# Summing the first values ahead of the transposes in the first step of each pair of heads

### Which function is being tuned?

```python
scores = scale * np.matmul(q, k.transpose(0, 1, 3, 2))
x = (psi_rel / psi_i)[..., None]
h = np.maximum(x @ w1 + b1, 0.0)
bias = h @ w2
scores = scores + bias.transpose(2, 0, 1)[None, :, :, :]
scores = scores - np.max(scores, axis=-1, keepdims=True)
attn = np.exp(scores)
attn = attn / (np.sum(attn, axis=-1, keepdims=True) + 1e-09)
out = np.matmul(attn, v)
...
gate = 1.0 / (1.0 + np.exp(-(x @ w_gate)))
val = x @ w_val
return (gate * val @ w_out).astype(np.float32)
```

### What does the change do?

In step 0 of each pair TensorE now issues the value products ahead of the transposes, as it did in step 1 already. In step 0 ScalarE makes the exponentials of both heads ahead of move a; it made one ahead and one behind. The other steps are as they were.

```diff
+        VALUES_FIRST = (0, 1)
...
-                if m != R:
-                    for u, place in units[:1]:
-                        exponentials(s, u, place)
+
+                ahead = len(units) if m == 0 else 0 if m == R else 1
+                for u, place in units[:ahead]:
+                    exponentials(s, u, place)
                 if 0 <= s - LAG < STEPS:
                     move_a(s - LAG)
-                for u, place in units if m == R else units[1:]:
+                for u, place in units[ahead:]:
                     exponentials(s, u, place)
...
-                if m == 1 and pair >= 1:
+                if m in VALUES_FIRST and pair >= 1:
                     values(pair - 1, *VALUE_SLOTS[m])
                 if 0 <= c < STEPS and c % SPP == R:
                     transpose_r(c)
                 elif 0 <= c < STEPS:
                     transpose_b(c)
                     transpose_a(c)
-                if m in (0, 2, 3) and pair >= 1:
+                if m in VALUE_SLOTS and m not in VALUES_FIRST and pair >= 1:
                     values(pair - 1, *VALUE_SLOTS[m])
```

### What does the profiler show before the change?

One profiled execution on the slowest core, in us unless ns is written; L12 is line 12 of the kernel. 1 busy time (PEld: TensorE's weight loads), 2 busy tenths in 40 slices (PEclk: granted clock), 3 DMA queues, 4 the chain that ended last, 5 costly groups with the idle time before them and its releaser, 6 DMA issues.

```text
span 747.1 us, 14203 instructions
## 1 busy us (share of the span) xinstructions
PE 721.5 (97%) x4944; PEld 587.7 (79%) x4944; DVE 508.5 (68%) x1066; ACT 456.6 (61%) x923; POOL 359.0 (48%) x482
## 2 busy tenths in 40 slices
PE   7778999999999999999999999999999999999998
PEld 4336666667766666679889998999899899989996
DVE  6996777777777777757932878585078768715841
ACT  6997777777777677667624753574267437515720
POOL 0002554555469898876645545453056265504500
PEclk9999999999999999999999999999999999999999
DMA  5886133222273222115310132221012421201001
GB/s 160 212 207 160 48 86 98 66 74 67 73 222 102 67 67 73 33 49 153 133 57 29 57 118 108 80 63 57 0 58 85 141 85 58 85 0 54 32 13 72
DMA packets 56598, 63.64 MB, mean 85 GB/s; under 512 B 22096, under 2 KB 47824, under 8 KB 56528
## 3 DMA queue, kind: packets, MB, share of 16 engines
q1 hardware_dynamic: 56096, 62.65, 28.6%
q10 hardware_dynamic: 432, 0.09, 0.1%
HBM read 42.67 MB, written 9.44 MB: 70 GB/s over the span
## 4 chain that ended last, share of the span: by engine, by line
PE 78%; DVE 9%; POOL 6%; issue 3%; ACT 3%; ACTq 0%; DVEq 0%; POOLq 0%
PE f_ps L1290 20%; PE z_ps L1235 19%; PE y_ps L1235 10%; PE v_ps L1197 9%; DVE feats L886 6%; PE so_ps L1143 5%; PE x_ps L1235 5%; PE ty_ps L1154 3%; PE tx_ps L1164 3%; POOL probs L551 2%; ACT probs L723 2%; PE so_ps L1138 1%; PE tx_ps L1177 1%; POOL xc L616 1%; PE tx_ps L1167 1%
## 5 line engine op out<-in xcount | busy, mean ns | idle before, releaser
L551 POOL TENSOR_SCALAR probs<-probs,recip 128x512 f32<-128x512 f32 x144 | 99.0, 699 | 146.7 <-DVE recip L931 146.7
L1235 PE MATMUL z_ps<-xc,wc 128*128 128x384 f32 x864 | 165.5, 336 | 0.6 <-DVE wc L964 0.5
L1235 PEld LDWEIGHTS z_ps<-xc,wc 128*128 128x128 f32 x864 | 150.6, 188 | 4.6 <-ACT keep L750 1.7
L723 ACT ACTIVATE probs<-neg_scores,neg_max 128x576 f32<-128x576 f32 x144 | 110.9, 770 | 62.8 <-DVE neg_max L911 62.8
L911 DVE CUSTOM_DVE_ANT_0 neg_scores<-so_ps,bias 128x576 f32<-128x576 f32 x128 | 91.9, 755 | 5.5 <-PE so_ps L1126 3.2
L578 POOL TENSOR_TENSOR wc<-t_raw,wc 128x512 fp32r<-128x512 f32 x37 | 48.9, 1322 | 87.7 <-ACT wc L742 87.6
L1235 PE MATMUL y_ps<-xc,wc 128*128 128x384 f32 x432 | 86.6, 334 | 0.5 <-DVE sig L980 0.5
L1290 PE MATMUL f_ps<-wo_h,h_h 128*128 128x512 f32 x216 | 84.4, 391 | 0.7 <-issue 0.7
L750 ACT ACTIVATE keep<-z_ps 128x384 f32<-128x384 f32 x108 | 52.9, 490 | 52.2 <-PE z_ps L1235 51.5
L1290 PE MATMUL f_ps<-wo_h,h_l 128*128 128x512 f32 x216 | 84.4, 391 | 0.0
L1290 PE MATMUL f_ps<-wo_l,h_h 128*128 128x512 f32 x216 | 84.2, 390 | 0.0
(11 more groups left out here) (112 smaller groups left out, 1439.6 us busy)
## 6 DMA issues: line engine op xcount, KB each, us to landing
qk_whole<-in_qk SPq DMA_DIRECT2D x16, 608.0 KB, 4.5
w_stage<-in_w_gate SPq DMA_DIRECT2D x18, 512.0 KB, 3.6
w_stage<-in_w_val SPq DMA_DIRECT2D x18, 512.0 KB, 3.6
bias<-bias_rows SPq DMA_DIRECT2D x12, 576.0 KB, 5.2
out<-out_sb SPq DMA_DIRECT2D x18, 256.0 KB, 2.0
v_main<-in_v SPq DMA_DIRECT2D x32, 128.0 KB, 2.3
x_whole<-attn_transposed SPq DMA_DIRECT2D x9, 384.0 KB, 6.1
wo_whole<-in_w_out SPq DMA_DIRECT2D x6, 512.0 KB, 4.7
```

Of the source, the lines that this page charges most:

```text
L551: nc.gpsimd.tensor_scalar(row, row, recip[:, stat(s, place)], 1.0, ALU.mult, ALU.mult).then_inc(normed, 1)
L723: nc.scalar.activation(probs[s % RING][:, place, :], neg_scores[:, shift_place(s, place), :], ACT.Exp, bias=neg_max[:, stat(s, place)], sc ...
L1235: last = nc.tensor.matmul(quad_ps[bank][n % 2][:, 0:CH], wc[:, n % 2, wl, W_PARTS.index(wp), t, :], xc[:, X_PARTS.index(x), xl, t, :], sta ...
```

### What were the times without the change?

| quantity | before |
|---|---|
| median time | 747.4 us |
| time of the profiled execution | 748.9 us |
| its span in the profile | 747.1 us |
| TensorE matmul (PE) busy | 721.5 us, 97% |
| VectorE (DVE) busy | 508.5 us, 68% |
| ScalarE (ACT) busy | 456.6 us, 61% |
| GpSimd (POOL) busy | 359.0 us, 48% |
| share of TensorE in the chain that ended last | 78% |

### Did it help?

The kernel now needs 0.92% less time.

The changed kernel takes 740.5 us (median of 4 runs, 740.46 to 741.78) against 747.4 us before (median of 4 runs, 747.34 to 747.5). The ratio is 0.9908 with a 95% interval of 0.9896 to 0.9921, so it is 6.9 us faster. For most kernels here the executions take one of two times, some 1.2 us apart, so a median can fall on either.

A forecast was written before the change was run, and what follows sets the result against it. TensorE was taken to bound the attention part, with waits for GpSimd. 9 x 0.37 + 6 x 0.96 = 9.1 us, less 1.2 us, leaves 7.9: 747.4 - 7.9 gives 739.5 us, range 736.5 to 744.0.

The forecast's parts named there:

- Hidden waits of 0.37 us in each of nine early pairs: Step 0 transposes on TensorE: 1.50 us against 1.13 in step 2, read as waits for GpSimd; 9 x 0.37 us.
- The two halves need each other: Step 1: VectorE's shift stands behind sums waiting 1.00 us; the exponential put ahead of a 0.68 us move clears this.
- The scores that come earlier just meet VectorE's shifts: After step 0: next scores 0.4 us earlier; step 0's VectorE shifts read as done 0.6 us before them, so it fits.
- 0.96 us in each of six late pairs: Step 0 of late pairs: TensorE idle 0.59 us ahead of transposes, then 1.50 us for them; 6 x 0.96 us.
- The reason for what I took off: Late pairs: GpSimd 15.4 us busy, hardly any room in pairs of 15.7 us; 0.2 us a pair off, 1.2 us.
- The way to slower: Step 1: late move a stalls TensorE's transposes 0.3 us beyond the gain in 15 pairs, 752 us; slower chance 0.04.

### Why was the prediction right, and where its sum was off?

The kernel became 6.9 us faster, 740.5 us against 747.4; the forecast was 739.5 us, in a range of 736.5 to 744.0. A pair of heads takes five steps, 0 to 4. The main cause is that in step 0 of each pair TensorE stood waiting between and ahead of its transposes for rows that GpSimd had not yet normalised, and that the change puts 1.45 us of value products, ready long before, into that wait. Step 0's transposes now take 1.13 us in place of 1.50 in every pair. In the late pairs, 10 to 15, where GpSimd also prepares the feed-forward layer, TensorE had stood idle ahead of them as well, 3.1 us in six waits, and none of that is left.

- **Hidden waits of 0.37 us in each of nine early pairs.** I read them from transposes that took 1.50 us in step 0 and 1.13 us in step 2, though the rows of the matmuls showed no idle time. Right: early pairs went from 15.99 to 15.63 us, 3.3 us over nine pairs, as reckoned. That these were waits for GpSimd the rows of TensorE's weight loads say outright, with 0.24 and 0.16 us of idle time between these transposes. It is also shown by the kernel before with VectorE's sum and reciprocal of step 3, which GpSimd needs, put ahead of its work on the scores of step 4 (the "shift"): the transposes of step 0 then took 1.14 us with the order of TensorE unchanged. That kernel took 750.0 us, since the later shift gave the time back: the scores of step 0 started 0.24 us later behind those of step 4.
- **The two halves need each other.** In step 0 ScalarE's second exponential now comes ahead of its move of the transposes out of PSUM. I held that this clears the way for VectorE's shift of step 1. Right, and more than a help: with TensorE's half alone the kernel took 750.8 us, slower than before, because TensorE then idled 0.54 us ahead of the scores of step 2. ScalarE's half alone took 746.3 us.
- **The scores that come earlier just meet VectorE's shifts.** I had read 0.6 us between the two, and took the scores to come 0.4 us earlier, so that it just fits. Right: in an early pair after the change the shifts of step 0 end at 110.67 us, and the scores of step 1 start at 110.92 us without waiting for them.
- **0.96 us in each of six late pairs,** 0.59 us of idle time ahead of the transposes of step 0 and 0.37 us within them. This is the term that was mis-sized. The time was won in step 0, but not kept: pairs 10 to 13 fell by 0.70 us each, from 16.73 to 16.03, where an early pair takes 15.63. I had taken off 0.2 us a pair; there it should have been 0.26. The two last pairs together won 0.81 us. In pair 15 the 0.96 us weren't there to be won: TensorE's idle time ahead of the transposes was 0.20 us before, not 0.59. And in pair 14 TensorE idles 0.74 us ahead of the scores of step 4 after the change, 0.34 us before it. That the total still came within 1 us is in part luck, since the reason for what I took off was wrong.
- **The reason for what I took off.** I said that GpSimd had hardly any room left. That was wrong. GpSimd still stood idle 0.32 us ahead of its normalisations, waiting for VectorE, and with its work unchanged late pairs went to 15.65 us when both exponentials came ahead of the move in steps 0 to 3 (738.1 us). What held them was VectorE's addition of 1e-9 to the row sums: beside a GpSimd instruction it took 0.25 to 0.96 us in place of 0.17, and with it waited the reciprocal, the next shift and the scores of step 4. Written as a reduction over two columns it took 0.16 us beside the same instruction, late pairs 15.63 us and the kernel 737.8 us.
- **The way to slower.** It was that the later move stalls the transposes of step 1. With both halves that didn't happen: in a late pair after the change the move starts at 253.24 us and takes 0.68 us, and those transposes start at 254.60 us.

Between the reduction (737.8 us) and no addition at all (736.5 us) lie 1.3 us by the medians and 1.8 us by the profiles, and all of it lies ahead of pair 1: from there to the end the profiles take 660.2 and 660.3 us. The first pair takes 51.15 us with the reduction and 50.49 us without an addition; the rest belongs to the start, which varies among executions of the same kernel. So in the late pairs the reduction gives back all that the addition had cost. Why the profiles start in one of two ways is open.

### What carries over to other kernels?

When the engine that sets the end must wait for a late result, put work there whose inputs are long ready, but follow what hangs on the postponed work as well: here the reorder of TensorE alone cost 3.4 us, and 6.9 us were won only with the move taken out of the other engine's chain. A stretch of work that takes longer in one place than in its twin (1.50 beside 1.13 us) can be a wait even where the matmuls show no idle time; here the weight loads showed it. Before saying that a busy engine "has no room", look at what ends its idle time, and at tiny instructions whose length varies: a 128x2 addition of 0.17 us that took up to 0.96 us cost the kernel 2.7 us by the medians and 3.3 us by the profiles from pair 1 on, and a change of its form got them back.

### What did the runs show of the hardware?

- A VectorE addition of a constant to 128x2 elements in SBUF took 0.17 us, but 0.78 us when GpSimd was at work on a two-input subtraction, and ended 0.02 us after it. It took 0.52 us beside a one-input rounding of 128x768, and 0.27 us beside a normalisation of 128x576, again ending with it (at 253.43 us in the kernel with the exponentials first in steps 0 and 1). It waited for one GpSimd instruction, not for the next: where it came in during the first of two subtractions in a row, it ended with the first (256.31 to 256.92 us, beside two of about 1 us each from 255.88 us on). A reduction over 128x4 took 0.16 us and a reciprocal of 128x2 0.17 us beside the same subtraction.
- The same addition on 128x1 took 0.15 us at 250.59 us while GpSimd was normalising (249.99 to 251.35 us), so one element per partition was not held up there; the 16 additions of this form took 0.15 to 0.16 us, beside normalisations only.
- It works the other way too: GpSimd's rounding of 128x768 took 1.49 us, started beside VectorE's 0.88 us subtraction of two tensors, and 0.84 us without it. Beside that lengthened piece VectorE's next addition took 0.52 us.
